# Two-layer attention and MoE kernel: attention's buffers moved to multiples of 32 bytes, the first two periods of the second layer filled, the last products reordered

## What was changed

- Attention's buffers in one big tensor now begin at multiples of 8 words (32 bytes), all but the second alpha buffer, and spare columns between tensors are moved or taken out. Before, those behind `a_in` began at odd multiples of a word or of 8 or 16 bytes.
- The down step 94 of the first layer stood by itself ahead of period 0, and step 95 was in period 0; now step 94 is in period 0 and step 95 in period 1. `wi_c` and `wo_b` change places in memory, so that the loads of the second layer's weights can wait for earlier steps. The copy of the last part's output moves from period 0 to period 1.
- ScalarE runs one small Lrelu ahead of the second layer.
- VectorE adds a tile's totals in periods 1 and 2 of the next tile (four instructions each) and no longer all eight in period 1; the sums for the next tile's input move by a period.
- The last period's down products have an order of their own: those that need only the direct blocks come first, those of the sums behind them, the two plain totals last. The last store is cut in three: one block, three blocks, and two blocks from ScalarE's queue.

```diff
-        WI_COLS, ATT_COLS = STEPS * 2 * PW, 11808
+        WI_COLS, ATT_COLS = STEPS * 2 * PW, 11824
-            raw_all = sb1("raw_all", RAWS * PW + LINES)
-            att_all = sb1("att_all", ATT_COLS + 2 * LINES)
+            raw_all = sb1("raw_all", RAWS * PW)
+            att_all = sb1("att_all", ATT_COLS)
...
-        a_in, at = cols(att_all, at, 2, SPAN + 1), at + 2 * (SPAN + 1)
+        a_in, at = cols(att_all, at, 2, SPAN + 1), at + 1040
...
-        h_t, at = cols(att_all, at, SPAN + 1), at + SPAN + 1
-        g_t, at = cols(att_all, at, SPAN), at + SPAN
-        seed_h, at = cols(att_all, at, SPAN + 1), at + SPAN + 1
-        seed_g, at = cols(att_all, at, SPAN), at + SPAN
+        h_t, at = cols(att_all, at, SPAN + 1), at + 520
+        g_t, at = cols(att_all, at, SPAN), at + 520
+        seed_h, at = cols(att_all, at, SPAN + 1), at + 520
+        seed_g, at = cols(att_all, at, SPAN), at + 520
...
+        wi_c = sb2("wi_c", 2 * CW, F32R)
         wo_b = sb2("wo_b", 8 * CW, F32R)
-        wi_c = sb2("wi_c", 2 * CW, F32R)
         final = cols(sb2("final", 3 * UNIT), 0, 3, UNIT)
-        wi_ab = sb2("wi_ab", 4 * CW + LINES, F32R)
+        wi_ab = sb2("wi_ab", 4 * CW, F32R)
+        sb2("line_gap", LINES)
         xm_all = sb2("xm_all", 40 * UNIT, F32R)
-        x2_all = sb2("x2_all", ATT_COLS + 2 * LINES - 40 * UNIT)
+        x2_all = sb2("x2_all", ATT_COLS - LINES - 40 * UNIT)
...
+            def store_last_out():
+                u = TILES - 1
+                sp.wait_ge(final_added, 8 * u + 2)
+                sp.dma_start(out[u, :, 0:UNIT], o2[:, 0]).then_inc(out_stored, 16)
+                sp.wait_ge(final_added, 8 * (u + 1))
+                sp.dma_start(out[u, :, UNIT:4 * UNIT], o2[:, 1:4].rearrange("p c t -> p (c t)")).then_inc(out_stored, 16)
...
                 elif p == 2:
-                    pool.wait_ge(down_done, LAYER)
+                    pool.wait_ge(comb_stored, 16 * PIECES)
+                    pool.wait_ge(down_done, LAYER - STEPS + 2)
...
+            def store_last_out():
+                act.wait_ge(final_copied, 2 * TILES)
+                nc.scalar.dma_start(out[TILES - 1, :, 4 * UNIT:6 * UNIT],
+                                    o2[:, 4:6].rearrange("p c t -> p (c t)")).then_inc(out_stored, 16)
...
-                if p == 0:
+                if p == 1:
                     out_step(PARTS - 1)
...
+            nc.scalar.activation(warm[:, 1:2], half_bias, ACT.Lrelu, alpha=0.01)
             hi_step(LAYER - 1)
...
+                if j == 2 and u:
+                    final_step(u - 1, 1)
                 if p:
                     gb_lo_step(p - 1)
                     gt_lo_step(p - 1, 0)
...
-                if j in (2, 3) and u + 1 < TILES:
-                    x_sum_step(u + 1, j - 2)
-                if j in (4, 5, 6) and u + 1 < TILES:
-                    x_mixed_lo_step(u + 1, j - 4)
+                if j in (3, 4) and u + 1 < TILES:
+                    x_sum_step(u + 1, j - 3)
+                if j == 5 and u + 1 < TILES:
+                    x_mixed_lo_step(u + 1, 0)
+                    x_mixed_lo_step(u + 1, 1)
+                if j == 6 and u + 1 < TILES:
+                    x_mixed_lo_step(u + 1, 2)
                 if j == 1 and u:
                     final_step(u - 1, 0)
-                    final_step(u - 1, 1)
...
+            def last_mixed_down():
+                p = PERIODS - 1
+                weights = (wo_mixed(STEPS - 1, True), wo_mixed(STEPS - 1, False))
+                moving = (g_mixed(p, True), g_mixed(p, False))
+                pe.wait_ge(gb_lo_ready, p + 1)
+                product(total(Q1), weights, V11, moving, GB11, False, True)
+                product(total(Q2), weights, V12, moving, GB21, False, True)
+                product(total(Q3), weights, S4, moving, GB22, False, True)
+                pe.wait_ge(gt_lo_ready, 2 * (p + 1))
+                product(total(Q6), weights, S2, moving, GT2, False, True)
+                product(total(Q7), weights, S3, moving, GT3, False, True).then_inc(totals_ready, 1)
+                product(total(Q5), weights, S1, moving, GT1, False, True)
+                product(total(Q4), weights, V22, moving, GT4, False, True).then_inc(totals_ready, 1)
+                product(total(C31), weights, V31, moving, GB11, False, False)
+                product(total(C31), weights, V32, moving, GB21, False, True)
+                product(total(C32), weights, V31, moving, GB12, False, False)
+                product(total(C32), weights, V32, moving, GB22, False, True).then_inc(mixed_down_done, 1)
...
-                    elif p == 0 and 1 <= part <= KD:
+                    elif 1 <= part <= KD:
                         if part == 1:
-                            down_wait(LAYER - 1)
-                        down_rows(LAYER - 1, part - 1)
+                            down_wait(LAYER - LAG + p)
+                        down_rows(LAYER - LAG + p, part - 1)
...
-            down(LAYER - LAG)
             for p in range(PERIODS):
                 period(p)
-            for p in range(PERIODS - 2, PERIODS):
-                for part in range(5):
-                    mixed_down(p, part)
+            for part in range(5):
+                mixed_down(PERIODS - 2, part)
+            last_mixed_down()
```

More of the change, by code:

```diff
@@ L71, in build @@
         half_bias = sb("half_bias", [P, 8])[:, 0:1]
-        warm = sb("warm", [P, 8])[:, 0:1]
+        warm = sb("warm", [P, 8])
         x_mix = cols(sb("x_mix", [P, 5 * UNIT]), 0, 5, UNIT)
-        WI_COLS, ATT_COLS = STEPS * 2 * PW, 11808
+        WI_COLS, ATT_COLS = STEPS * 2 * PW, 11824
         with ExitStack() as first:
@@ L366, in _ @@
                     load_x2(p // STEPS + 1)
-            store_out(TILES - 1)
-            sp.wait_ge(out_stored, 16 * TILES)
+            store_last_out()
+            sp.wait_ge(out_stored, 16 * (TILES + 2))
         @blk.gpsimd
@@ L421, in load_wo @@
                 pool.wait_ge(comb_stored, 16 * PIECES)
-                pool.wait_ge(hidden_ready if j < 4 else down_done, LAYER - STEPS + (2, 3, 5, 6)[j % 4])
+                if j < 4:
+                    pool.wait_ge(hidden_ready, LAYER - STEPS + (2, 3, 5, 6)[j])
+                else:
+                    pool.wait_ge(down_done, LAYER - STEPS + (3, 5, 6, 8)[j - 4])
                 nc.gpsimd.dma_start(wo_piece(j), wc_dram[WO, j]).then_inc(wo_loaded[j], 16)
@@ L452, in _ @@
                     load_wo((2, 3, 5, 6).index(G - LAYER + STEPS))
+                if G == LAYER - 3:
+                    load_wi(2)
             load_wo(4)
-            load_wi(2)
             load_wo(5)
@@ L593, in _ @@
             act.wait_ge(dve_consts, 4)
-            nc.scalar.activation(warm[:], half_bias[:], ACT.Copy)
+            nc.scalar.activation(warm[:, 0:1], half_bias[:], ACT.Copy)
             act.wait_ge(pool_consts, 5)
```

## The computation

```python
def _attn_ref(q, k, v, alpha):          # (4, 8, 768, 48)
    for t in range(S):
        state = alpha[:, :, t, :, None] * state + np.einsum('bhd,bhe->bhde', k[:, :, t], v[:, :, t])
        y[:, :, t] = np.einsum('bhd,bhde->bhe', q[:, :, t], state)

def _moe_ref(x, w_in, w_out):           # 3072 x 384 -> 2048 -> 384
    h = x @ w_in
    g = np.where(h >= 1, h, np.where(h <= -1, 0.0, (h + 1) ** 2 / 4))
    return g @ w_out

def _moe2_ref(x, w_in, w_out):          # the same sizes
    h = x @ w_in
    g = np.maximum(0.01 * h, h)
    return g @ w_out

def reference(q, k, v, alpha, ...):
    x = _attn_ref(...) as 3072 tokens x 384
    return _moe2_ref(_moe_ref(x))
```

## Baseline

| | us |
|---|---|
| median of 3 runs | 889.59 |
| lowest, highest | 885.0, 890.46 |
| the profiled execution's own time | 886.37 |
| its span | 884.6 |
| PE busy | 862.7 (98%) |
| DVE busy | 610.6 (69%) |
| ACT busy | 432.1 (49%) |
| POOL busy | 292.2 (33%) |
| chain that ended last | PE 90%, DVE 5%, ACT 3%, issue 2% |

### Profiler output for the unedited kernel

The page is one execution under the profiler, slowest core; times in us unless marked ns, Lnnn a source line. Parts: engine busy times, 40 slices in busy tenths (PEclk is TensorE's granted clock), DMA queues, the critical chain, the costliest instruction groups (busy, mean ns, idle before and its releaser), DMA issues.

```text
span 884.6 us, 21807 instructions
## 1 busy us (share of the span) xinstructions
PE 862.7 (98%) x8976; PEld 844.5 (95%) x8976; DVE 610.6 (69%) x1016; ACT 432.1 (49%) x783; POOL 292.2 (33%) x263
## 2 busy tenths in 40 slices
PE   5899999999999999999999989999999999999997
PEld 4899999999999999999999989999999999999997
DVE  6986666666666666665544467788787777777765
ACT  3543333333333443432233367666666666576663
POOL 4785555555555555554332410000000000000000
PEclk9999999999999999999999999999999999999999
DMA  7632333344444333333121796554565554544630
GB/s 263 229 112 87 130 139 120 139 132 166 144 158 147 137 139 120 138 103 132 48 103 55 238 360 227 194 183 160 196 197 196 166 187 171 177 161 162 197 108 36
DMA packets 33218, 138.30 MB, mean 156 GB/s; under 512 B 3680, under 2 KB 3680, under 8 KB 23904
## 3 DMA queue, kind: packets, MB, share of 16 engines
q1 hardware_dynamic: 25056, 70.85, 23.0%
q0 software_dynamic: 8064, 66.06, 22.2%
HBM read 108.59 MB, written 28.31 MB: 155 GB/s over the span
## 4 chain that ended last, share of the span: by engine, by line
PE 90%; DVE 5%; ACT 3%; issue 2%; DVEq 0%; ACTq 0%
PE hid L912 24%; PE acc L924 23%; PE att L952 18%; PE acc L952 9%; PE hid L952 8%; PE att L1081 4%; PE att L1057 3%; PE att L1068 1%; ACT gm_all L547 1%; PE att L1044 1%; DVE g_in_all L767 1%; DVE att_all L644 0%; ACT g_in_all L530 0%; DVE gm_all L783 0%; DVE g_in_all L770 0%
## 5 line engine op out<-in xcount | busy, mean ns | idle before, releaser
L912 PE MATMUL hid<-x_all,w 128*128 128x256 f32 x1728 | 221.8, 283 | 4.9 <-DVE w L711 3.2
L402 POOL TENSOR_TENSOR g_all<-act_all,g_all 128x512 fp32r<-128x512 f32 x96 | 148.6, 1548 | 226.4 <-ACT g_all L475 226.4
L912 PEld LDWEIGHTS hid<-x_all,w 128*128 128x128 f32 x1728 | 207.9, 189 | 12.4 <-issue 9.7
L924 PE MATMUL acc<-g_all,w 128*128 128x256 f32 x1728 | 217.8, 280 | 0.0
L924 PEld LDWEIGHTS acc<-g_all,w 128*128 128x128 f32 x1728 | 207.7, 189 | 0.0
L701 DVE TENSOR_TENSOR hid<-hid,act_all 128x512 f32<-128x512 f32 x96 | 67.1, 699 | 157.0 <-ACT act_all L468 157.0
L952 PE MATMUL att<-xm_all,wi_ab 128*128 128x256 f32 x1056 | 148.6, 279 | 3.3 <-ACT partial L579 2.4
L468 ACT ACTIVATE act_all<-hid,half_bias 128x512 f32<-128x512 f32 x96 | 66.1, 689 | 161.8 <-PE hid L912 161.8
L952 PEld LDWEIGHTS att<-xm_all,wi_ab 128*128 128x128 f32 x1056 | 132.8, 188 | 5.9 <-ACT partial L579 3.6
L475 ACT ACTIVATE g_all<-act_all 128x512 fp32r<-128x512 f32 x96 | 60.7, 632 | 110.7 <-DVE act_all L706 110.6
L530 ACT ACTIVATE g_in_all<-g_in_all 128x256 f32<-128x256 f32 x144 | 60.2, 418 | 88.5 <-DVE g_in_all L834 49.5
(11 more groups left out here) (103 smaller groups left out, 1127.5 us busy)
## 6 DMA issues: line engine op xcount, KB each, us to landing
wi_ab<-mixed_weights POOLq DMA_DIRECT2D x32, 1152.0 KB, 5.6
mixed_weights<-raw_all SPq DMA_DIRECT2D x16, 1152.0 KB, 6.8
wi_c<-mixed_weights POOLq DMA_DIRECT2D x16, 1152.0 KB, 5.7
raw_all<-w_dram SPq DMA_DIRECT2D x32, 384.0 KB, 6.0
att_all<-alpha_dram SPq DMA_DIRECT2D x24, 258.5 KB, 3.0
att_all<-k_dram SPq DMA_DIRECT2D x24, 256.0 KB, 2.6
att_all<-q_dram SPq DMA_DIRECT2D x24, 256.0 KB, 3.7
att_all<-v_dram SPq DMA_DIRECT2D x24, 256.0 KB, 4.2
```

Of the source, the lines that this page charges most:

```text
L402: nc.gpsimd.tensor_tensor(g_lo[:, G % GB, :], g_f[:, G % 2, :], g_hi[:, G % GB, :].bitcast(F32), ALU.subtract).then_inc(g_lo_ready, 1)
L912: last = nc.tensor.matmul(hid[:, G % 2, sub * PT:(sub + 1) * PT], wt[:, f, sub * P:(sub + 1) * P], x[:, part % 2, f, :], start=(f == 0 and ...
L924: last = nc.tensor.matmul(acc[:, o, 0:PT], wt[:, sub, o * P:(o + 1) * P], g[:, G % GB, sub * PT:(sub + 1) * PT], start=(j == 0 and sub == ...
```

## Timing with the edit

The edit saved 1.3% of the run time.

The changed kernel takes 875.41 us (median of 4 runs, 874.45 to 877.26), the kernel before 887.3 us (median of its 4 runs, 884.1 to 890.46). The ratio is 0.9872, 95% interval 0.984 to 0.9903: 1.3% faster. The profiled execution took 874.45 us, its span is 872.7 us against 884.6.

What follows compares the result with a forecast made beforehand. TensorE was taken to bound the kernel, busy for 862.7 of 884.6 us. The terms minus 2.0, 0.3, 1.2 and 0.8 sum to minus 4.3 us, from 889.59 to 885.3 us, range 880 to 889.

Steps and rivals of the forecast that it cites:

- the layers' border: Between first and second layer: small Lrelu loads ScalarE's table ahead, 18 matmuls fill period 1; nearly all 2.2 us idle goes, minus 2.0 us.
- the tiles' borders: Second layer, some 1.3 us idle: half of VectorE's adding still stands ahead of a block TensorE awaits; minus 0.3 us.
- the end: Last products and store: nine matmuls go ahead of the last sums, totals complete some 0.8 us earlier, smaller stores; minus 1.2 us.
- the addresses: New starts of attention's buffers: no row shows a cost in attention's 58 us of matmuls; small gain, minus 0.8 us.
- The rival way: Period 2: first down product awaits the output's copy, totals make six waits up to 1 us, addresses gain nothing; 892 us.

## Review

### Why the prediction was wrong: the starts of attention's buffers set the pace of the other matmuls

The main cause of the gain is the starts of attention's buffers. They set the distance in time at which the first layer's own matmuls follow each other, although these matmuls read none of attention's buffers. With these starts alone, and every other tensor and the order of the work as before, the kernel took 878.78 us against 888.48 (ratio 0.9899, interval 0.9871 to 0.9927). With the whole change except the starts it took 885.81 us against 886.28 (ratio 1.0002). The whole change has 0.9872.

The forecast of minus 4.3 us was 2.0 at the layers' border, 0.3 at the tiles' borders, 1.2 at the end and 0.8 for the addresses. The span of the profiled execution fell by 11.9 us: 1.9 at the layers' border, 1.7 in the second layer, 1.35 at the end, and 7.0 in the first layer. The forecast started from a median of 889.59 us, which came out at 887.3 with a fourth run; that explains another 2.3 us of the miss.

*The failed step: the addresses, counted at minus 0.8 us.* The prediction did say that the new addresses could change the pace of matmuls. But it looked for the cost in attention's own instructions, 58 us of matmuls, and said that no row showed one. Those instructions indeed did not change. The cost stood in the rows of others: in the profile before, 18 matmuls of the first layer took 2.12 us behind attention's transposes and scores and 2.04 us behind its mix (the matmuls that apply the scores), on operands in the same tensors, at a granted clock of 1.00 and with no idle time. That is 117.8 ns from start to start against 113.3. A group of attention leaves TensorE at one of two paces, and it stays there for the next 18 to 72 matmuls or more, until the next group. Before, 1628 of 2991 such distances in the first layer were slow, after 82 of 3032. The 1546 distances less at 4.5 ns each give 1546 x 0.0045 = 7.0 us, and the stretch up to the layers' border is 7.0 us shorter. What the slow groups cost could be read before the run: had all 1628 gone fast, that would have been 7.3 us. That the starts would take it away could not be read there.

*The second layer.* In the profiled execution before, it ran some 60 us, one tile, at the slow pace (505 matmuls in a window of 60 us that holds 524 in the kernel with the starts alone). From its first product down to its last product up it took 350.37 us before and 348.70 after. Which executions have a slow second layer is not explained, and the starts alone do not decide it: with only q, k and v back at their old starts the first layer was fast and most of the second slow, and with the later buffers back as well it was the other way round. So how much of the ratios above is owed to the second layer's pace stays open.

*The totals in two periods, forecast as minus 0.3 at the tiles' borders: nothing that the rows show.* From the start of the first product down to that of the last product up it is 348.4 us with the starts alone and all eight totals in one period, and 348.4 us with the whole change. The waiting only moved. In the kernel before TensorE waits for ScalarE's copy, 2.6 us in 7 times (1.3 of it at the layers' border), and other short stalls count as busy; after, it waits at each tile's border for VectorE's last total (us in all, times, longest):

```profile
PE acc L976 <- DVE o L828: 3.9, 5, 0.8
```

*The layers' border, with the small Lrelu ahead and period 1 filled: about right.* Forecast minus 2.0, found minus 1.9 (15.45 to 13.59 us from the end of down step 93, the last in front of the reordered part, to the first product down). The idle time in it fell by 1.5, from 2.2 to 0.7 us, with ScalarE's table loaded 12 us earlier. How the 1.9 us divide between the table and the fill was not run.

*The end, with its products reordered and the store cut: right.* Forecast minus 1.2, found minus 1.35. The last totals are done 9.2 us after the last product up in place of 10.1, so 0.9 us earlier where 0.8 was forecast, and from there to the end it takes 3.2 us in place of 3.7, where 0.4 was.

*The rival way, 892 us,* by waits for the output's copy and for the totals: the first product down did wait for the copy, but only 0.12 us on the chain, and the waits at the tiles were 0.8 us each and replaced others. It did not happen.

*The parts other than the starts are worth about 3 us by the rows* (1.9 + 1.35), and by the medians 0.9872 against 0.9899, intervals that overlap. That they brought nothing without the starts is explained only in part: in that kernel's profiled execution the second layer ran at 117.8 ns for most of its length and took 10.4 us more than after, which is more than the first layer's 6.7. It was the second slowest of ten executions, which spread over 6 us, and how the pace of the second layer is drawn in each of them is not settled. Another 2 us are drawn at the very start: in some profiled executions, with old starts and with new ones, attention's first groups ran in about half the time (0.58 us for 32 small matmuls in place of 1.01), though the recorded clock is 1.00 in both. The kernel with the starts alone had this in its profiled execution, so that of its 10.1 us of span 6.3 are the first layer's pace and 1.8 the second layer's; the kernels before and after both had the late start, and their 11.9 us hold nothing of it.

*What sets the pace, as far as the runs go.* First, which starts: with q, k and v off by 8 bytes alone, or k_n, scores, states and identity off by 16 bytes alone, the first layer kept the fast pace (160 and 84 slow distances of some 3030); with both off, it lost it again (1299 of 3004) and the second layer began 5.8 us later. These are three kernels with one execution each. Second, the place of the tensors behind attention's, from which the first layer's moving operands come: with them 64 bytes further on, all 2883 distances stood at 120.0 ns, and the kernel took 907.11 us, while the same starts without those 64 bytes took 878.78. Whether their distance to the weights counts, or their own address, no run tells apart. What in the chip makes several paces out of the same matmuls is not shown. It is no plain rule of 32 bytes: the kernel after still has slow stretches, 36 to 43 and 56 to 63 us, behind aligned buffers, and with the starts alone one group in each cycle stayed slow, which the rest of the change took away.

The Trainium skill, "TensorE: Matmul & The Clock Gate", section "Wait — 56ns, not 53.3ns?", has matmuls in a row start N / 2.4 GHz plus about 2.5 ns apart, once the clock is up; for 256 columns that would be 109.2 ns, an estimate from that page. The matmuls here each have a weight load of their own, and at a granted clock of 1.00, which is 2.4 GHz, the trace has them 113.3, 117.8 or 120.0 ns apart: 4 to 11 ns above the estimate and not at one distance, and the measurement decides. The Trainium skill, "SBUF — State Buffer", section "Operand start alignment", asks that an operand start at a multiple of its element size; all starts here, old and new, are multiples of 4 bytes, and the runs show that among starts which all meet that rule the matmuls behind ran at different paces.

### What to carry to other kernels

Before costing a change of addresses, compare groups of identical matmuls along the chain: where the same 18 instructions take 2.04 us in one place and 2.12 in another with no idle time and a full clock, the surplus may be time that a layout can give back, and it can sit in instructions that read nothing of what the layout moves. When TensorE is 98% busy, count matmuls of one shape per window rather than busy time: here 1942 before and 1985 after between 100 and 380 us. To test a layout, change one thing and keep every other tensor in its place to the byte: 64 bytes of added length turned a gain of 1.0% into a loss of 2.3%. And look at more than one execution before ascribing a few us: here the second layer's pace and the first microseconds differed between the profiled executions by up to 10 and by 2 us.

### What the runs showed of the hardware that was not expected

- TensorE has several steady paces for the same stream of 128 x 128 by 128 x 256 fp32r matmuls at a granted clock of 1.00: 113.3, 117.8 and 120.0 ns from start to start. A pace holds for tens of matmuls (in the second layer of one execution for 239 us). In seven of the eight profiled executions, from 38 us on, it changes only within five matmuls of a place where the stream is interrupted, by other matmuls or by a wait; in the second layer of the kernel with the longer tensor it also changes in between.
- The profile books both paces as busy: 280.00 of 280.00 us with 3369 matmuls before and 3412 after.
- Moving the tensors of the moving operands by 64 bytes, the weights staying, matters: 120.0 ns in the whole first layer, 13.6 us more in it than before, and some 6 us more in the second, where `gm_all` moved as well. The kernel as a whole loses 2.3%.
- Attention's first matmuls ran in two speeds, 1.01 or 0.58 us for the same 32, while the recorded clock was 1.00 in both.
- Starts that are no multiples of 32 bytes cost nothing in the instructions on them: the scans on VectorE stayed at 1226 and 1946 to 1961 ns, attention's matmuls at 272 to 285 ns.
